# Two of six weight blocks turned by split fp32r products, and another load order, in the opening of a fused FFT and MoE kernel

## The diff under test

Blocks 0 to 3 are turned in fp32 as before, now one after the other. Blocks 4 and 5 are split by ACT and DVE into two fp32r parts, as is the DFT table, and are turned by three fp32r products in place of one fp32 product. The load order goes from w0, w1, x0, w2, x1, w3, x2, w4, x3, w5, x4, x5 to w0, x0, w1, x1, w2, w3, w4, x2, w5, x3, x4, x5, with x5 behind the landing of x4. The three loads of `todd` wait one for the other, and those of `tev` for the last of them and for the turned blocks. Some instructions change places on each engine.

```diff
@@ SyncE
         sp.dma_start(wraw[0][:, WCOL:WC], w1[0, :, WCOL:WC]).then_inc(w_in[0], 16)
+        load_x(0)
         load_w(1)
-        load_x(0)
+        load_x(1)
         load_w(2)
-        load_x(1)
         load_w(3)
+        load_w(4)
         load_x(2)
-        load_w(4)
+        load_w(5)
         load_x(3)
-        load_w(5)
         load_x(4)
+        sp.wait_ge(x_in[1], 32)
         load_x(5)
@@ GpSimd
-        for m, (done, count) in enumerate(((x_in[1], 16), (x_in[2], 16), (x_in[0], 32))):
-            pool.wait_ge(done, count)
+        for m, done in enumerate((x_in[2], odd_in[0], odd_in[1])):
+            pool.wait_ge(done, 16)
             pool.dma_start(todd[:, m, ...], todd_in[m]).then_inc(odd_in[m], 16)
-        pool.wait_ge(x_in[1], 32)
+        pool.wait_ge(odd_in[2], 16)
+        pool.wait_ge(w_done, 2 * WCH)
         for i in range(2 * M):
             pool.dma_start(tev[:, i // M, i % M, ...], tev_in[i]).then_inc(ev_in[i], 16)
@@ ScalarE
+        act.wait_ge(d_in, 16)
+        nc.scalar.activation(dhl[:, 0, :], draw[:, :], ACT.Copy).then_inc(d_hi, 1)
+        def split_hi_w(i):
+            act.wait_ge(w_in[i % 4], 32)
+            nc.scalar.activation(wh[i], wraw[i % 4][:, :], ACT.Copy).then_inc(w_hi, 1)
...
         turned_hi(2)
+        turned_hi(3, (0,))
+        split_hi_w(4)
+        turned_hi(3, (1,))
         turned_lo(1)
+        split_hi_w(5)
+        odd_x_hi(1)
         turned_lo(0)
...
@@ VectorE
+        def split_lo_w(i):
+            dve.wait_ge(w_hi, i - 3)
+            nc.vector.tensor_tensor(wl[i], wraw[i % 4][:, :], wh[i].bitcast(F32), ALU.subtract).then_inc(w_lo, 1)
+
+        dve.wait_ge(d_hi, 1)
+        nc.vector.tensor_tensor(dhl[:, 1, :], draw[:, :], dhl[:, 0, :].bitcast(F32), ALU.subtract).then_inc(d_lo, 1)
...
-        for i in range(XT - 1):
+        for i in range(XT - 2):
             fold_rows(i + 1)
+            if i == 1:
+                split_lo_w(4)
             fold_quarter(i)
             fold_cols(i + 1)
+            if i == 1:
+                split_lo_w(5)
             odd_x_lo(i)
-            if i == XT - 2:
-                combine(0)
             fold_half(i + 1)
+        combine(0)
+        odd_x_lo(4)
         mirror(0, 0)
+        fold_rows(5)
+        fold_quarter(4)
+        fold_cols(5)
+        mirror(0, 1)
+        fold_half(5)
+        fold_quarter(5)
         odd_x_lo(5)
@@ TensorE
+        def turn_split(i):
+            dh, dl = (dhl[:, l, :].rearrange("p (h n) -> p h n", h=HALVES) for l in range(2))
+            pe.wait_ge(d_lo, 1)
+            pe.wait_ge(w_lo, i - 3)
+            for n in range(2):
+                pe.wait_ge(wt_lo, lows(FREED[i], n))
+                cols = slice(n * P, n * P + P)
+                for h in range(HALVES):
+                    part = slice(h * WCOL, (h + 1) * WCOL)
+                    nc.tensor.matmul(TURNED[i][n][:, :], dh[:, h, cols], wh[i][:, part], start=h == 0, stop=False)
+                    nc.tensor.matmul(TURNED[i][n][:, :], dh[:, h, cols], wl[i][:, part], start=False, stop=False)
+                    done = nc.tensor.matmul(TURNED[i][n][:, :], dl[:, h, cols], wh[i][:, part], start=False, stop=h == HALVES - 1)
                 done.then_inc(w_done, 1)
...
-        for i in range(3):
+        for i in range(4):
             turn(i)
-        for i in RESTS[0:3]:
+        for i in RESTS[0:4]:
             turn_rest(i)
-        turn(3)
-        turn(4)
+        turn_split(4)
+        turn_split(5)
         odd_tile(0).then_inc(odd_used, 1)
-        turn_rest(3)
         turn_rest(4)
+        turn_rest(5)
         odd_tile(1).then_inc(odd_used, 1)
-        turn(5)
         odd_tile(2)
-        turn_rest(5)
         even_part(0, 0)
         even_part(0, 1)
         odd_tile(3)
-        odd_tile(4)
         for half in range(2):
             even_rest(0, 0, half)
-        odd_tile(5)
+        odd_tile(4)
+        even_part(1, 0, range(2))
         for half in range(2):
             even_rest(0, 1, half)
-        even_part(1, 0)
+        odd_tile(5)
+        even_part(1, 0, range(2, M))
         even_part(1, 1)
```

More of the change, by code:

```diff
@@ L81, in build @@
     R = W0 + 8 * F1
-    xin = [put(f"xin{i}", at, [2, 4, ROW]) for i, at in enumerate((R, R + 2064, R + 10784))]
+    xin = [put(f"xin{i}", at, [2, 4, ROW]) for i, at in enumerate((R, R + 2064, R + 12816))]
     tt = put("tt", R + 4128, [2, 2, 2 * P])
-    gg = [put(f"gg{i}", at, [2, 4, P]) for i, at in enumerate((R + 5152, R + 13312))]
+    gg = [put(f"gg{i}", at, [2, 4, P]) for i, at in enumerate((R + 5152, R + 11760))]
     xoh, xol = put("xoh", R + 6176, [NX, 2, 2, P], F32R), put("xol", R + 25504, [NX, 2, 2, P], F32R)
@@ L91, in build @@
     draw = put("draw", R + 28464, [HALVES * CW])
+    dhl = put("dhl", R + 28976, [2, HALVES * CW], F32R)
     nyq_row = put("nyq_row", R + 30720, [2, EH[0]])
@@ L99, in build @@
     wraw = [put("wraw0", 0, [WC]), put("wraw1", SP_, [WC]), put("wraw2", R + 8736, [WC]), put("wraw3", R + 9760, [WC])]
+    wh = {4: pq[:, 0, WC:2 * WC], 5: put("wh5", R + 19392, [WC], F32R)[:, :]}
+    wl = {4: pq[:, 1, WC:2 * WC], 5: put("wl5", R + 20416, [WC], F32R)[:, :]}
     nyq = put("nyq", R, [PAIRS])
@@ L124, in build @@
     banks = [top.enter_context(nc.psum_tensor(f"bank{i}", [P, 512], F32)) for i in range(8)]
-    TURNED = [banks[i:i + 2] for i in (0, 2, 6, 2, 0, 2)]
-    RESTS = (1, 0, 2, 3, 4, 5)
-    FREED = {3: 1, 4: 0, 5: 3}
+    TURNED = [banks[i:i + 2] for i in (0, 2, 6, 4, 2, 0)]
+    RESTS = (1, 0, 3, 2, 4, 5)
+    FREED = {4: 1, 5: 0}
     lows = lambda i, n: 2 * RESTS.index(i) + n + 1
@@ L156, in build @@
     w0_in = sem("w0_in")
+    d_hi, d_lo, w_hi, w_lo = (sem(n) for n in ("d_hi", "d_lo", "w_hi", "w_lo"))
     zeros, blank = sem("zeros"), sem("blank")
@@ L556, in _ @@
         turned_hi(2)
+        turned_hi(3, (0,))
+        split_hi_w(4)
+        turned_hi(3, (1,))
         turned_lo(1)
+        split_hi_w(5)
+        odd_x_hi(1)
         turned_lo(0)
-        odd_x_hi(1)
-        turned_hi(3, (0,))
+        turned_hi(4, (0,))
+        turned_lo(3)
+        turned_hi(4, (1,))
         turned_lo(2)
-        turned_hi(3, (1,))
-        turned_hi(4)
+        turned_hi(5, (0,))
         odd_x_hi(2)
-        turned_lo(3)
+        turned_hi(5, (1,))
+        turned_lo(4)
+        turned_lo(5)
         odd_x_hi(3)
-        turned_lo(4)
-        turned_hi(5)
+        copy_h(0)
         odd_x_hi(4)
-        copy_h(0)
-        turned_lo(5)
         def out1_hi(i):
             act.wait_ge(o1_in[i], 16)
+            if i == 1:
+                act.wait_ge(fold_o, XT)
+                act.wait_ge(mid_d, XT)
+                act.wait_ge(xo_lo, XT)
             nc.scalar.activation(wo[:, i, 0, :, :], stage1(i), ACT.Copy, scale=SCALE1).then_inc(o1_hi, 1)
-        act.wait_ge(fold_o, XT)
-        out1_hi(0)
         even_copy(0, 0)
+        odd_hi(0, (0,))
         even_copy(0, 1)
-        odd_x_hi(5)
-        odd_hi(0, (0,))
         even_hi(0, 0)
         odd_hi(0, (1,))
+        even_lo(0, 0)
+        out1_hi(0)
         even_hi(0, 1)
-        even_lo(0, 0)
+        odd_x_hi(5)
         even_lo(0, 1)
@@ L823, in _ @@
         fold_half(0)
-        for i in range(XT - 1):
+        for i in range(XT - 2):
             fold_rows(i + 1)
+            if i == 1:
+                split_lo_w(4)
             fold_quarter(i)
             fold_cols(i + 1)
+            if i == 1:
+                split_lo_w(5)
             odd_x_lo(i)
-            if i == XT - 2:
-                combine(0)
             fold_half(i + 1)
+        combine(0)
+        odd_x_lo(4)
         mirror(0, 0)
+        fold_rows(5)
[4 more added lines that the diff above has]
+        fold_quarter(5)
         odd_x_lo(5)
-        fold_quarter(5)
-        mirror(0, 1)
         odd_rest(0, range(4))
@@ L1036, in turn @@
             else:
-                pe.wait_ge(w_in[i % 4], 16 * (i // 4) + 16)
+                pe.wait_ge(w_in[i], 16)
             for n in range(2):
-                if i in FREED:
-                    pe.wait_ge(wt_lo, lows(FREED[i], n))
                 for h in range(HALVES):
@@ L1043, in turn @@
                         pe.wait_ge(w_in[0], 16)
-                    done = nc.tensor.matmul(TURNED[i][n][:, :], turns[:, h, n * P:n * P + P], wraw[i % 4][:, h * WCOL:(h + 1) * WCOL],
+                    done = nc.tensor.matmul(TURNED[i][n][:, :], turns[:, h, n * P:n * P + P], wraw[i][:, h * WCOL:(h + 1) * WCOL],
                                             start=h == 0, stop=h == HALVES - 1)
+                done.then_inc(w_done, 1)
+        def turn_split(i):
[10 more added lines that the diff above has]
+                    done = nc.tensor.matmul(TURNED[i][n][:, :], dl[:, h, cols], wh[i][:, part], start=False, stop=h == HALVES - 1)
                 done.then_inc(w_done, 1)
@@ L1058, in odd_tile @@
             pe.wait_ge(odd_in[m], 16)
+            if i == 0:
+                pe.wait_ge(wt_lo, lows(3, 1))
             for q in qs:
```

(6 more changed lines are left out.)

## The program it belongs to

```python
def _attn_ref(x):                       # x: 2 x 3008 x 256, fp32
    X = np.fft.fft(x, axis=1)
    X = np.fft.fft(X, axis=2)
    return X.real.astype(np.float32)

def _moe_ref(x, w_gate, w_val, w_out):  # 6016 tokens, 256 -> 1536 -> 256
    gate = 1.0 / (1.0 + np.exp(-(x @ w_gate)))
    val = x @ w_val
    return (gate * val @ w_out).astype(np.float32)

def _moe2_ref(x, w_in, w_out):          # 256 -> 2048 -> 256
    h = x @ w_in
    g = h * np.cos(h)
    return (g @ w_out).astype(np.float32)
```

## Baseline

| | before |
|---|---|
| time, median of 3 | 949.29 us |
| time of the profiled execution | 949.54 us, span 947.7 us |
| PE busy | 942.1 us (99%) |
| DVE, ACT, POOL busy | 738.5, 590.6, 649.1 us |
| chain that ended last | PE 98%, DVE 1% |
| PE busy, 5.00 to 56.00 us | all of it |
| DMA busy share, 5.00 to 33.50 us | 0.99 to 1.04 |
| PE busy, 56.00 to 80.00 us | 23.31 us |

### Its profile

The page is one execution under the profiler, slowest core; times in us unless marked ns, Lnnn a source line. Parts: engine busy times, 40 slices in busy tenths (PEclk is TensorE's granted clock), DMA queues, the critical chain, the costliest instruction groups (busy, mean ns, idle before and its releaser), DMA issues.

```text
span 947.7 us, 14322 instructions
## 1 busy us (share of the span) xinstructions
PE 942.1 (99%) x4136; PEld 767.9 (81%) x4136; DVE 738.5 (78%) x1153; ACT 590.6 (62%) x1082; POOL 649.1 (68%) x526
## 2 busy tenths in 40 slices
PE   9999999999999999999999999999999999999998
PEld 4778888888888888888888888888888888888886
DVE  5979988888888888998766766777676667667666
ACT  4655445445455445555677777677767767777765
POOL 3138778888888799799476666756756665775452
PEclk9999999999999999999999999999999999999999
DMA  9720111211210301213600200110020011001001
GB/s 364 243 90 1 34 45 45 84 43 44 83 66 22 126 33 51 97 43 125 252 1 1 87 1 1 44 44 1 1 87 0 1 44 44 1 1 44 1 1 44
DMA packets 23937, 55.53 MB, mean 59 GB/s; under 512 B 7838, under 2 KB 14762, under 8 KB 23114
## 3 DMA queue, kind: packets, MB, share of 16 engines
q1 hardware_dynamic: 22780, 51.10, 14.9%
q0 software_dynamic: 960, 3.54, 1.0%
q10 hardware_dynamic: 144, 0.26, 0.1%
HBM read 34.66 MB, written 20.24 MB: 58 GB/s over the span
## 4 chain that ended last, share of the span: by engine, by line
PE 98%; DVE 1%; POOL 0%; issue 0%; ACT 0%; DVEq 0%; ACTq 0%; POOLq 0%
PE bank L1215 24%; PE bank L1155 20%; PE bank L1235 9%; PE bank L1237 9%; PE bank L1236 9%; PE bank L1191 7%; PE bank L1192 7%; PE bank L1193 7%; PE bank L1044 2%; PE bank L1072 1%; PE bank L1098 1%; PE bank L1078 0%; PE bank L1123 0%; PE bank L1052 0%; PE bank L1102 0%
## 5 line engine op out<-in xcount | busy, mean ns | idle before, releaser
L446 POOL TENSOR_TENSOR gl<-gv,gh 128x502 fp32r<-128x502 f32 x189 | 241.9, 1291 | 183.1 <-ACT gh L695 183.1
L428 POOL TENSOR_TENSOR al<-act_,ah 128x502 fp32r<-128x502 f32 x144 | 189.7, 1339 | 4.8 <-ACT ah L601 4.7
L956 DVE TENSOR_TENSOR gv<-sn,bank 128x502 f32<-128x502 f32 x192 | 129.7, 676 | 51.2 <-ACT sn L687 48.8
L948 DVE SCALAR_TENSOR_TENSOR rem<-rnd,bank 128x502 f32<-128x502 int32 x192 | 125.5, 674 | 55.8 <-ACT rnd L680 55.4
L695 ACT ACTIVATE gh<-gv 128x502 fp32r<-128x502 f32 x192 | 118.5, 617 | 80.8 <-DVE gv L956 80.6
L423 POOL TENSOR_TENSOR act_<-gate,val 128x502 f32<-128x502 f32 x72 | 112.9, 1568 | 67.1 <-DVE val L892 61.4
L601 ACT ACTIVATE ah<-act_ 128x502 fp32r<-128x502 f32 x144 | 89.5, 625 | 108.1 <-PE bank L1193 47.0
L687 ACT ACTIVATE sn<-rem 128x502 f32<-128x502 f32 x192 | 119.0, 620 | 51.8 <-DVE rem L948 51.8
L1235 PE MATMUL bank<-gh,wo 128*128 128x502 f32 x380 | 148.6, 391 | 0.1
L1237 PE MATMUL bank<-gh,wo 128*128 128x502 f32 x380 | 148.1, 390 | 0.0
L1236 PE MATMUL bank<-gl,wo 128*128 128x502 f32 x380 | 147.9, 389 | 0.0
(11 more groups left out here) (127 smaller groups left out, 1634.7 us busy)
## 6 DMA issues: line engine op xcount, KB each, us to landing
xin<-xq SPq DMA_DIRECT2D x6, 1032.0 KB, 11.5
x_d<-xr SPq DMA_DIRECT2D x6, 1004.0 KB, 3.8
xr<-x_d SPq DMA_DIRECT2D x6, 1004.0 KB, 4.8
out<-yo SPq DMA_DIRECT2D x10, 502.0 KB, 2.8
wo_d<-wot SPq DMA_DIRECT2D x8, 512.0 KB, 2.6
wo<-wo_d SPq DMA_DIRECT2D x8, 512.0 KB, 4.9
w_d<-w2t SPq DMA_DIRECT2D x4, 896.0 KB, 4.7
w2b<-w_d SPq DMA_DIRECT2D x8, 448.0 KB, 6.1
```

The lines of the kernel that those rows point to most:

```text
L428: nc.gpsimd.tensor_tensor(al[:, f % 2, s, :], act_[:, s, :], ah[:, f % 2, s, :].bitcast(F32), ALU.subtract).then_inc(a_lo, 1)
L446: nc.gpsimd.tensor_tensor(gl[:, e, :], gv[:, e, :], gh[:, e, :].bitcast(F32), ALU.subtract).then_inc(g_lo, 1)
L956: nc.vector.tensor_tensor(gv[:, e, :], sn[:, e % 2, :], bank_of(q, (C11, C12, C22, CHAIN)[e]), ALU.mult).then_inc(gvs, 1)
```

## Measured

The edit cost 0.95% of the run time.

The kernel became slower: 958.39 us (median of 4 runs, 956.38 to 960.24), against 949.26 us (4 runs, 949.06 to 949.52) before. The ratio is 1.0095, 95% interval 1.0077 to 1.0113.

What follows compares the result with a forecast made beforehand. TensorE was taken to bound the opening, busy throughout from 5 to 56 us. Saving 1.36 us, losing 0.4 us at early weight loads and about 1.7 us at table loads gave +0.7 us: 950.0 us, range 947.7 to 952.8 us.

Steps and rivals of the forecast that it cites:

- the chain of table loads: Opening: the todd loads wait for one another, the first issued when x2 lands, about 18.6 us; called the larger risk.
- What the table loads cost: Opening: todd loads of 4 to 6 us each make TensorE wait 1 to 4 us in all, tev loads included.
- the 9.0 us that the row of before gave: Time one todd load took to land among other loads in the profile before the change.
- "953 us or more": Slow end of the forecast: kernel time if each todd load took 9 us.
- The clock: Opening: the prediction has no term for TensorE running at a lower clock after a wait.
- What TensorE saves: Opening, two blocks: twelve fp32r products take 2.76 us a block against 3.44 us in fp32, saving 1.36 us.
- the earlier needs: Opening: TensorE wants the first todd table near 28 us, the second near 31 us, the third near 34 us.
- The early waits for w1 and w2: Opening: w1 lands at 10.03 us as block 0 ends, costing some 0.2 us, and w2 about as much.
- the added 3 us of VectorE: Opening: splits add about 3 us to VectorE, off TensorE; VectorE starts about 1.3 us earlier.

## Looking back

### Why the prediction was wrong

950.0 us was forecast, in a range of 947.7 to 952.8 us; 958.39 us was measured. The place of the risk was seen, the chain of table loads; how much it costs was not.

**The main cause.** The three loads of the odd tables wait for one another, the first for the third token tile (x2), and the loads of the even tables wait for the third. By the trace: x2 in at 18.5 us, then 7.5, 6.5 and 6.4 us for the three loads and 4.8 us for the even tables, with 0.3 to 0.5 us between them, and TensorE starts the first even part at 45.22 us in place of 36.26 us. That is 8.96 us; 1.85 us more go in that part itself, at the lower clock. With the three odd-table loads waiting for tile loads as before the change, and the even-table loads only for the turned blocks, the changed kernel took 948.46 us (this is called "gates freed" below), 9.5 us less than the 957.93 us of the changed kernel in a second series of runs. With the chain of gates put into the kernel before and nothing else, that one went from 949.24 to 956.45 us.

**What the table loads cost: the step that failed.** The forecast put the waits for tables at 1 to 4 us, about 1.7 us likeliest; they were 2.4, 4.4 and 1.0 us, 7.8 us in all. Two things were wrong in it. First, a load was put at 4 to 6 us because the DMA engines would be less crowded; the three took 6.4 to 7.5 us. Second, the chain was not added up to its end, and its last link, the even tables, was all but left out. With gates freed TensorE takes up the three odd tables at 27.7, 30.8 and 33.1 us (the forecast had 28, 31 and 34 us) and the even tables at 35.2 us. From x2 at 18.6 us, four loads in turn at 5 us each end at 38.6 us, 3.4 us late; at 6 us each at 42.6 us, 7.4 us late; at the 9.0 us that the row of before gave, the odd tables alone end at 45.6 us. So even the forecast's own load times allow more than 4 us, and neither 952.8 us, the upper end of the range, nor "953 us or more" for 9 us each follows from them. The measured sum was 18.5 + 7.5 + 6.5 + 6.4 + 4.8 + 1.4 of gaps = 45.1 us.

**The clock: put at nothing.** TensorE, idle 4.4 us in one wait, came back at a granted clock of 0.50, and the first even part took 4.18 us for 2.33 us. In two kernels where TensorE multiplied zeros during its waits, and the clock stood at 1.00 in that part, it took 2.33 and 2.41 us, and the stretch from it to the first MoE 19.28 and 19.36 us, as before the change (19.31 us), for 21.12 and 21.33 us in the changed kernel. That is 1.8 to 2.0 us. In the time the price is less clear: a kernel in which such products ended before the tables landed took 956.82 us for 957.93 us, with spreads that overlap.

**What TensorE saves (forecast 1.36 us): right.** With gates freed, the kernel with split products took 948.46 us and the same kernel with fp32 products 949.70 us: 1.24 us. The forecast took this off waits that it counted against the earlier needs (28, 31 and 34 us), which is sound. But where the landing of the last table sets the start of the even part, as in the changed kernel, work done sooner ahead of it only makes the wait longer, and the saving cannot show in the time.

**The early waits for w1 and w2 (forecast 0.2 us and about as much): about right in sum.** A wait for w1 stands in 7 of the 11 profiles with the new order, at 0.4 to 1.3 us; none is listed for w2, but block 2 took 3.79 us with x0 first and 3.43 us with w1 first. With w1 ahead of x0 again (and w2 ahead of x1), and gates freed, the kernel took 947.71 us for 948.45 us: 0.7 us, with spreads that overlap.

**ScalarE and VectorE:** the added 3 us of VectorE cost nothing, as forecast. With gates freed TensorE waited for neither engine in the opening.

**Left open.** Why the table loads took 6.4 to 7.5 us here and 4.6 to 4.9 us at the least was not taken apart; other loads ran beside the first two. Two element-wise loads of 12 KB each run beside the third (issued at 35.15 us, 39.51 us before the change). Held back until the even tables were in, they left the kernel at 956.12 us for 957.93 us, but with overlapping spreads, and the third load took 4.8 us in two other kernels with those loads beside it. So their part in the loss is not shown.

### What to carry to other kernels

Where loads are put one behind the other, write the chain out, start, each landing time from a row, gap, up to the moment at which the consumer wants the last, before any saving on the consumer is counted; a saving ahead of a late landing only lengthens the wait for it. Count in the last link too, here the even tables. A gate that keeps loads from crowding others saves little per load (9.0 to 6.5 us here) and costs the whole of the overlap. When one profile of a kernel is compared with one of another, take a second of the same kernel first: the third table load took 6.4 us in one execution of the changed kernel and 5.5 us in the next, which is over half of the difference that the element-wise loads were to explain. With gates freed and w1 first, the idea itself was worth 1.5 us: 947.71 us, ratio 0.9985 (0.9976 to 0.9994).

### What the runs showed of the hardware that was not expected

- Tiny packets: in 33 to 46 us, 7,213 packets carried 2.47 MB, 957 carried 2.40 MB with the element-wise loads held back. From 38 to 39 us the DMA engines were 0.95 busy at 66 GB/s in the changed kernel; from 41 to 42 us, where the element-wise loads run almost alone, they were 0.81 busy at 14 GB/s with gates freed and 0.72 busy at 6 GB/s before the change. That this slows a big load beside them is not shown.
- The first block starts slow and turns fast at a moment that varies, though the granted clock is given as 1.00 all along. In the kernel before, weight loads take 0.33 us until 7.5 us and 0.19 us after; in the changed kernel's first profile they take 0.19 us from 5.3 us on, and block 0 is done at 8.50 us in place of 9.85 us. Over the profiles here it is done at 8.50 to 9.91 us, which decides whether a w1 that lands at 9.7 us is late. The Trainium skill, TensorE: Matmul & The Clock Gate, section What's actually happening, says that TensorE starts throttled and that activity releases it; the weight loads agree, the column of the granted clock does not show it.
- The changed kernel spread more than the kernel before: 956.38 to 960.24 us in four runs, 949.06 to 949.52 us before. In its two profiles the clock fell at different places, once after the 4.4 us wait (about 39 us), once after the 2.5 us one (about 34 us).
